# Turning u through HBM scratch instead of on TensorE, with h issued four tiles early

**Trace summary.** The page is one execution under the profiler, slowest core; times in us unless marked ns, Lnnn a source line. Parts: engine busy times, 40 slices in busy tenths (PEclk is TensorE's granted clock), DMA queues, the critical chain, the costliest instruction groups (busy, mean ns, idle before and its releaser), DMA issues.

```text
span 365.2 us, 11161 instructions
## 1 busy us (share of the span) xinstructions
PE 311.7 (85%) x4610; PEld 225.9 (62%) x4610; DVE 179.8 (49%) x291; ACT 158.5 (43%) x269; POOL 92.7 (25%) x220
## 2 busy tenths in 40 slices
PE   1476767869787678999987999999999999999995
PEld 1364555557575432342233788888888888888884
DVE  0445334555553228400146757667567567567440
ACT  1213231535354331140068466565565565665641
POOL 4131111122320000000039823324224224224230
PEclk9998578999998988999989999999999999999999
DMA  8969776999996998999940000100100100100101
GB/s 313 368 237 356 281 292 217 332 387 390 416 342 218 338 404 291 397 429 424 400 166 0 30 30 30 57 29 29 57 29 29 57 29 29 57 29 31 55 31 58
DMA packets 14617, 70.23 MB, mean 192 GB/s; under 512 B 1536, under 2 KB 1664, under 8 KB 12928
## 3 DMA queue, kind: packets, MB, share of 16 engines
q1 hardware_dynamic: 14592, 69.87, 50.1%
HBM read 63.58 MB, written 6.29 MB: 191 GB/s over the span
## 4 chain that ended last, share of the span: by engine, by line
PE 74%; issue 10%; DMA 6%; ACT 4%; DVE 3%; SPq 1%; POOL 0%; POOLq 0%; DVEq 0%; ACTq 0%
PE psum L870 35%; PE psum L886 6%; PE psum L614 6%; PE psum L648 5%; DMA w_in_sb<-in_w_in_dram 5%; PE psum L789 4%; PE psum L685 4%; PE psum L633 3%; PE psum L857 3%; PE psum L625 2%; DMA fixed<-in_fixed_dram 2%; PE psum L672 2%; PE psum L826 1%; PE psum L846 1%; DVE u_sb L601 1%
## 5 line engine op out<-in xcount | busy, mean ns | idle before, releaser
L870 PE MATMUL psum<-Wh,utH 128*128 128x512 f32 x192 | 77.0, 401 | 0.3 <-DVE utL L576 0.3
L870 PE MATMUL psum<-Wl,utH 128*128 128x512 f32 x192 | 75.0, 391 | 0.0
L870 PE MATMUL psum<-Wh,utL 128*128 128x512 f32 x192 | 74.8, 390 | 0.0
L576 DVE TENSOR_TENSOR utL<-psum,utH 128x512 fp32r<-128x512 f32 x48 | 33.1, 691 | 54.2 <-ACT utH L441 54.2
L432 ACT ACTIVATE e_sb<-psum,negmax 128x1024 f32<-128x1024 f32 x24 | 26.8, 1115 | 36.7 <-DVE negmax L585 32.8
L292 POOL COPY kW<-qk 128x1344 f32<-128x1344 f32 x16 | 20.9, 1308 | 80.5 <-DMA qk<-in_qk_dram 80.5
L870 PEld LDWEIGHTS psum<-Wl,utH 128*128 128x128 f32 x192 | 36.0, 188 | 7.7
L870 PEld LDWEIGHTS psum<-Wh,utH 128*128 128x128 f32 x192 | 36.1, 188 | 7.3 <-DVE utL L576 0.7
L870 PEld LDWEIGHTS psum<-Wh,utL 128*128 128x128 f32 x192 | 36.2, 188 | 6.7
L614 PE MATMUL psum<-kW,qk 64*32 64x64 f32 x1536 | 22.8, 260 | 14.9 <-DMA fixed<-in_fixed_dram 7.8
L463 DVE TENSOR_REDUCE nmax<-psum 128x12 f32<-128x768 f32 x16 | 15.3, 958 | 36.8 <-PE psum L614 36.8
(11 more groups left out here) (112 smaller groups left out, 438.6 us busy)
## 6 DMA issues: line engine op xcount, KB each, us to landing
qk<-in_qk_dram SPq DMA_DIRECT2D x16, 784.0 KB, 7.0
vW<-in_v_dram SPq DMA_DIRECT2D x16, 780.0 KB, 6.0
ring<-in_w_dram SPq DMA_DIRECT2D x24, 512.0 KB, 7.1
slot<-in_w_dram SPq DMA_DIRECT2D x6, 2048.0 KB, 11.4
ring<-in_w_dram SPq DMA_DIRECT2D x3, 2048.0 KB, 12.3
out_dram<-o_sb SPq DMA_DIRECT2D x24, 256.0 KB, 2.0
slot<-in_w_dram SPq DMA_DIRECT2D x2, 1024.0 KB, 11.6
w_in_sb<-in_w_in_dram SPq DMA_DIRECT2D x2, 1024.0 KB, 16.0
```

The lines of the kernel that those rows point to most:

```text
L576: dve.tensor_tensor(utL[:, pp, cs, :].rearrange("p c t -> p (c t)"), psum[:, 4 + half, :], utH[:, pp, cs, :].bitcast(F32).rearrange("p c t ...
L870: last = pe.matmul(psum[:, 6 + p, :], a[:, p, c, :], w[:, c, :], start=(c == 0 and a is utH and w is Wh), stop=(c == FC2 - 1 and w is Wl))
```

**Old kernel.**

| | before |
|---|---|
| time, median of 3 runs | 370.18 us (369.74 to 373.37) |
| the profiled execution's own time | 367.02 us |
| its span | 365.2 us |
| TensorE busy | 311.7 us (85%) |
| VectorE busy | 179.8 us (49%) |
| ScalarE busy | 158.5 us (43%) |
| GpSimd busy | 92.7 us (25%) |
| TensorE's mean granted clock | 0.952 |

**Computes.**

```python
h = x @ w_in                                  # 3072 x 1024
e = np.exp(h - h.max(-1))
solu = h * e / (e.sum(-1) + 1e-09)
mu, var = solu.mean(-1), solu.var(-1)
ln = (solu - mu) / np.sqrt(var + 1e-06) * g_ln
return ln @ w_out                             # 3072 x 512
```

**Modification.** From tile 5 (the sixth) on, VectorE transposes u in blocks of 32 x 32 into `blocks`, SyncE stores that to HBM scratch and reads it back in four transfers that bring the blocks to their places in `uT`. ScalarE and GpSimd split uT into utH and utL. h of tile i is issued in the step in which the products of tile i-4 are. Maxima, sums and scales have a column for each tile, and GpSimd computes scales for two tiles at a time. The preparation of w_out changes too: ScalarE makes Wh with the scaling in one instruction, VectorE makes Wl, and the first tile's products with Wl come after those with Wh. The first tiles are written out one by one.

```diff
 # SyncE
+            def bounce(k, p):
+                sp.wait_ge(turned, k - (BY_PE - 1))
+                wait(sp, ut_in[p], k * 32 - 32 * halved(p))
+                sp.dma_start(turned_dram[p], blocks[:, p, :]).then_inc(sent[p], 16)
+                sp.wait_ge(sent[p], k * 8 - (8 * halved(p) - 16))
+                if k >= BY_PE + 2:
+                    sp.wait_ge(lo_pool, k * 2 - (2 * BY_PE + 2))
+                for to in range(4):
+                    sp.dma_start(uT[to * 32:(to + 1) * 32, p],
+                                 turned_dram[p].rearrange("(q f) (to c) -> to f q c", q=4, to=4)[to])\
+                        .then_inc(ut_in[p], 16)
+            def tile(i, p):
+                pp = 1 - p
+                if has(i, 5):
+                    store(i - 5, pp)
+                if has(i, 1):
+                    bounce(i - 1, pp)
 # GpSimd
+            def low(k, p):
+                for half in range(2):
+                    cs = slice(4 * half, 4 * half + 4)
+                    pool.wait_ge(hi_done, k * 2 + (1 + half))
+                    pool.wait_ge(y_ready, k - 1)
+                    pool.tensor_tensor(utL[:, p, cs, :].rearrange("k c (q t) -> k c q t", q=4),
+                                       uT[:, p].rearrange("k q (c t) -> k c q t", c=FC2)[:, cs],
+                                       utH[:, p, cs, :].bitcast(F32).rearrange("k c (q t) -> k c q t", q=4),
+                                       ALU.subtract).then_inc(lo_pool, 1)
+            def tile(i, p):
+                pp = 1 - p
+                if has(i, -1):
+                    restage(i + 1)
+                if has(i, 3):
+                    low(i - 3, pp)
+                if i % 2 == 0 and has(i, 3):
+                    scales(i - 4)
 # ScalarE
-                    if c < W_ACT:
-                        act.activation(wraw[:, c, :], wraw[:, c, :], ACT.Copy, scale=g_sb[:, c:c + 1])\
-                            .then_inc(w_scaled_act, 1)
-                    act.activation(Wh[:, c, :], wraw[:, c, :], ACT.Copy).then_inc(w_high, 1)
+                    act.activation(Wh[:, c, :], wraw[:, c, :], ACT.Copy, scale=g_sb[:, c:c + 1]).then_inc(w_high, 1)
+            def high(k, p):
+                act.wait_ge(ut_in[p], k * 32 - (32 * halved(p) - 64))
+                act.wait_ge(y_ready, k - 1)
+                for half in range(2):
+                    cs = slice(4 * half, 4 * half + 4)
+                    act.activation(utH[:, p, cs, :].rearrange("k c (q t) -> k c q t", q=4),
+                                   uT[:, p].rearrange("k q (c t) -> k c q t", c=FC2)[:, cs], ACT.Copy)\
+                        .then_inc(hi_done, 1)
+            def tile(i, p):
+                pp = 1 - p
+                if has(i, 5):
+                    evacuate(i - 5, pp)
+                if has(i, 0):
+                    exps(i, p)
+                if has(i, 3):
+                    high(i - 3, pp)
+                if has(i, 1):
+                    squares(i - 1, pp)
 # VectorE
+            def w_lows(first, last):
+                for c in range(first, last):
+                    dve.wait_ge(w_high, c + 1)
+                    dve.scalar_tensor_tensor(out=Wl[:, c, :], in0=wraw[:, c, :], scalar=g_sb[:, c:c + 1],
+                                             in1=Wh[:, c, :].bitcast(F32), op0=ALU.mult, op1=ALU.subtract)\
+                        .then_inc(w_low, 1)
+            def turn(k, p):
+                dve.wait_ge(uc_ready, k + 1)
+                if k >= BY_PE + 2:
+                    dve.wait_ge(sent[p], k * 8 - 8 * halved(p))
+                dve.transpose(blocks[:, p, :].rearrange("f (to c t) -> f c to t", to=4, c=FC2),
+                              u_sb[:, p, :].rearrange("t (c to f) -> t c to f", c=FC2, to=4)).then_inc(turned, 1)
+            def tile(i, p):
+                pp = 1 - p
+                if has(i, 0):
+                    maxima(i, p)
+                if has(i, 1):
+                    turn(i - 1, pp)
+                if has(i, 0):
+                    weigh(i, p)
+                    centre(i, p)
 # TensorE
+            def tile(i, p):
+                if has(i, 0):
+                    hidden(i, p)
+                if has(i, 4):
+                    products(i - 4, p, 0)
+                    products(i - 4, p, 1)
```

More of the change, by code:

```diff
@@ L265, in _, with store @@
                     .then_inc(wout_in[h], 16)
[L267 to L272, removed]
+            def store(k, p):
+                sp.wait_ge(y_evac, k + 1)
+                sp.dma_start(out[bass.ds(k * P, P), :], o_sb[:, p, :]).then_inc(stored[p], 16)
+            def bounce(k, p):
[15 more added lines that the diff above has]
+                    bounce(i - 1, pp)
+            for k in range(3):
+                store(k, k % 2)
+            bounce(BY_PE, BY_PE % 2)
+            store(3, 1)
+            for k in (BY_PE + 1, BY_PE + 2):
+                bounce(k, k % 2)
+            for i in range(FIRST, OT + 5):
+                tile(i, i % 2)
             for p in range(2):
@@ L302, in _ @@
                 stage(i, i)
[L303 to L341, removed]
@@ L343, in _ @@
-            over_tiles(pool, tile)
+            for i in range(2, 5):
+                restage(i)
+            scales(0)
+            restage(5)
+            restage(6)
+            scales(2)
+            restage(7)
+            restage(8)
+            scales(4)
+            restage(FIRST)
+            low(BY_PE, BY_PE % 2)
+            for i in range(FIRST, OT + 5):
+                tile(i, i % 2)
         @block.scalar
@@ L424, in _ @@
                     .then_inc(m_high, 1)
[L425 to L451, removed]
@@ L453, in _, with exps, squares @@
-            over_tiles(act, tile)
+            prepare(2, 6)
+            def exps(i, p):
+                act.wait_ge(nm_ready, i + 1)
+                wait(act, u_done, i - 1)
+                act.activation(e_sb[:, p, :], psum[:, 2 * p:2 * p + 2, :].rearrange("p a b -> p (a b)"), ACT.Exp,
+                               bias=negmax[:, column(i)], accum_out=esum[:, column(i)]).then_inc(e_done, 1)
+            def squares(i, p):
+                act.wait_ge(uc_ready, i + 1)
+                wait(act, sq_done, i)
+                act.activation(junk[:], u_sb[:, p, :], ACT.Square, accum_out=ssq[:, column(i)]).then_inc(sq_done, 1)
@@ new lines, in evacuate @@
+            def evacuate(k, p):
+                act.wait_ge(y_ready, k + 1)
+                act.wait_ge(s_ready, k // 2 + 1)
+                wait(act, stored[p], k * 8 - 8 * p)
+                act.activation(o_sb[:, p, :], psum[:, 6 + p, :], ACT.Copy, scale=scale[:, column(k)]).then_inc(y_evac, 1)
+            def tile(i, p):
[8 more added lines that the diff above has]
+                    squares(i - 1, pp)
@@ new lines, in _ @@
+            exps(0, 0)
+            prepare(6, FC2)
+            high_of_turned(0)
+            exps(1, 1)
+            squares(0, 0)
+            exps(2, 0)
+            high_of_turned(1)
+            squares(1, 1)
+            exps(3, 1)
+            evacuate(0, 0)
+            high_of_turned(2)
+            squares(2, 0)
+            exps(4, 0)
+            squares(3, 1)
+            evacuate(1, 1)
+            high_of_turned(3)
+            exps(5, 1)
+            squares(4, 0)
+            exps(6, 0)
@@ L455, in _ @@
+            evacuate(2, 0)
+            high_of_turned(4)
+            squares(5, 1)
+            exps(7, 1)
+            squares(6, 0)
+            evacuate(3, 1)
+            high(5, 1)
+            exps(8, 0)
+            squares(7, 1)
+            for i in range(FIRST, OT + 5):
+                tile(i, i % 2)
         @block.vector
@@ L569, in _ @@
                                   ALU.subtract).then_inc(m_ready, 1)
[L571 to L578, removed]
@@ L580, in tile @@
-            def tile(i, p, h, t, y):
-                pp = 1 - p
[L582 to L596, removed]
-                if t:
-                    low(i, 1, pp)
-                if h:
-                    dve.wait_ge(mean_done, i + 1)
-                    dve.tensor_scalar(u_sb[:, p, :], u_sb[:, p, :], negmean[:, p, :], None, ALU.add)\
-                        .then_inc(uc_ready, 1)
@@ L604, in _, with low @@
-            over_tiles(dve, tile)
+            def w_lows(first, last):
[4 more added lines that the diff above has]
+                        .then_inc(w_low, 1)
+            def low(k):
+                for half in range(2):
+                    dve.wait_ge(hi_done, k * 2 + 1 + half)
+                    wait(dve, y_ready, k - 1)
+                    cs = slice(4 * half, 4 * half + 4)
+                    dve.tensor_tensor(utL[:, k % 2, cs, :].rearrange("p c t -> p (c t)"), psum[:, 4 + half, :],
+                                      utH[:, k % 2, cs, :].bitcast(F32).rearrange("p c t -> p (c t)"), ALU.subtract)\
+                        .then_inc(lo_done, 1)
@@ new lines, in _ @@
+            maxima(2, 0)
+            weigh(1, 1)
+            centre(1, 1)
```

(85 more changed lines are left out.)

148 lines of the change are left out of this document (91 added, 57 removed).

**Forecast.** The prediction took TensorE's issue to bound the last stage: 370.2 less 15.0 for the transposes of 19 tiles and 1 for the start gives 354 us, range 350 to 363.

**Effect.** The kernel now needs 3.5% less time.

| | before | after |
|---|---|---|
| time, median | 370.0 us (369.74 to 373.37) | 357.63 us (357.43 to 359.02) |
| ratio, with its 95% interval | | 0.9653 [0.9593, 0.9714] |
| last stage (first matmul for h to last product) | 171.3 us | 161.7 us |
| step of a tile in that stage | 6.79 us | 6.21 us |
| TensorE's own work in a step | 6.79 us | 5.89 us |

A forecast was written before the change was run, and what follows sets the result against it.

The forecast's parts named there:

- main term: Last stage: eight transposes of u leave TensorE for tiles 5 to 23, 19 x 0.79 = 15.0 us saved.
- TensorE's issue bounds the stage: Last stage, 24 tiles: TensorE runs without a gap, so a tile costs what it issues, together 6.7 us.
- What is added fits under a step of 5.9 us: Last stage: the work added to the other engines and SyncE must fit under 5.9 us a tile.
- the engines' sums of work: Last stage, per tile: VectorE stays near 5 us, GpSimd comes near 4.5 us, ScalarE keeps its work.
- SyncE's serial round: Last stage: send, wait, four reads, store; tightest chain, sending perhaps 3 to 3.5 us, issues another, against 5.9.
- The preparation of w_out by ScalarE and VectorE gains 1 us: Stage start: VectorE makes Wl instead of GpSimd, first products no longer wait piece by piece: about 1 us more.
- Four tiles of lead hide the latency: Last stage: four tiles of lead hide the latency itself of SyncE's sending and reading back; no size given.
- Slower, at 376 us, if SyncE takes 7 us or more a tile: Last stage: 1 KB pieces hold SyncE 7 us or more a tile, about 376 us; slower by over 1%: 0.11.

**Why the prediction was right in its main term and 3.6 us short.**

**TensorE's issue bounds the stage, so taking the eight transposes of a tile off it for 19 tiles pays: right, and more than said.** The forecast read 0.79 us a tile from the timeline, 15.0 us in all. With nothing else in the way, a step fell from 6.79 to 5.89 us, 0.90 a tile and 17.1 us for 19. The transposes also cost something beside their own time: in the kernel before, the second product behind them starts 0.31 us after the first, and the others 0.23. With the waits described below cut as well, the last stage took 154.9 us instead of 171.3.

**What is added fits under a step of 5.9 us: the step that failed, by 0.3 us a tile.** It held for the engines' sums of work, which were near the forecast's (the block transpose took 1.23 us, a subtraction on GpSimd 1.49, where 1.1 to 1.8 and 1.4 were estimated): with every engine's work still there and only the orders below changed, TensorE ran 5.89 us a step. It did not hold for two chains of waits, in which the engines and the transfers follow each other:

- SyncE's serial round (send a tile, wait until it has landed, issue its four reads, issue the store of another) was named as the tightest and put at 3 to 3.5 us for the send and 1 for the issues. It is 3.8 for the send, 1.8 for the four read issues and 0.5 for the store: 6.1 us, and 6.25 in the mean of the changed kernel's first profile, where some sends took up to 4.3. With the other chain cut and this one left, the kernel ran at 6.05 us a step.
- A loop that the forecast did not see, over two tiles: GpSimd subtracts, then makes the scales; ScalarE evicts o with the scale, then makes the exponential; VectorE makes u, centres it and takes the next maximum; ScalarE makes the next exponential and utH; GpSimd subtracts again. It takes 12.2 us for two tiles. With SyncE's wait for the send left out, so that the reads brought other data at the same cost, the steps were 6.06 us.

Two pairs of kernels show that it was these two. In a kernel in which SyncE had been given a lead by a stall at the start, moving the scales ahead of the subtractions took the steps from 6.08 to 5.89 us. In the changed kernel with the scales moved already, letting SyncE send before it stores, so that the store is issued while the send is under way, shortened its round to 5.5 us and took the steps from 6.05 to 5.93, all but one at 5.89.

That is the main cause of the difference to the forecast: 14 steps at 6.21 instead of 5.89 are 4.4 us, and at the end TensorE waited another 1.9 us (1.23, 0.21 and 0.46) for tiles that came back late from HBM. So 17.1 us were gained on TensorE and 6.3 given back to waits, which makes 10.8 us. The last stage became 9.7 us shorter in the profile these numbers are from, so 1.1 us are not accounted for (the later first product is 0.25 of them), and 11.5 us shorter in a second one, whose steps were 6.11. The tail behind it became 0.7 shorter. The rest of the 12.4 us is the varying part ahead of the stage: the two profiled executions compared here, 367.0 and 359.0 us, are only 8.0 apart, as in the second of them the stage began 2.4 us later.

**That 354 us came within 3.6 of the measured time is in part luck.** The transposes were worth 2.1 us more than the forecast gave them, which made up for a third of the 6.3 us of waits that it had put at nothing.

**The preparation of w_out by ScalarE and VectorE gains 1 us: not so.** Put into the kernel before alone, it made the last stage 2.6 us longer (173.9 instead of 171.3) in the one execution that was profiled, and the median time shows no gain. VectorE is the busy engine in the stage's first 10 us (busy for 9.8 us between 190 and 200 us in the kernel after, 5.8 before), and the pieces of Wl stand ahead of the maxima and of u. In the full change the loss is nearly gone, though its first product still comes 9.97 us after the stage's start instead of 9.72: there ScalarE makes utH of the first tile ahead of the second exponential, 7.5 us after the stage's start, and behind it, at 9.7 us, with the new preparation alone. The forecast compared what a piece costs GpSimd and VectorE, and not which of them the first tile waits for: in both kernels its first product waited for utL from VectorE and not for Wl.

**Four tiles of lead hide the latency: true only where the lead is there.** It was in the steady steps. At the end TensorE has no h left to issue and needs 5.45 us a tile, SyncE's rounds are still 6.1 to 6.4 us, and the last products started 6.5 us behind the issue of their tile's reads (341.75 to 348.28 us) instead of 7.8 in the steady steps. And in a kernel in which the read of the first such tile stood behind a store that waited for its eviction, TensorE stood still for 4.6 us.

**Slower, at 376 us, if SyncE takes 7 us or more a tile:** the mechanism was real, its size was 6.1. By these numbers a round above 6.79 us would have been needed to lose anything; no run had one.

**The order of the work mattered beside the transposes.** In the kernel before, with six of a tile's eight transposes left out, a step did not fall by 0.64 us, as at first, but by 0.41, to 6.38, since in its order ScalarE and VectorE wait for each other over that time. The change does away with that chain in two ways, as it moves the subtractions for utL from VectorE to GpSimd and issues h two tiles earlier; which of them opened the way to 5.89 was not tested.

A kernel with the scales ahead of the subtractions and the sends ahead of the stores takes 352.2 us: 6.6 us less than the changed kernel run beside it, and 0.9505 [0.9462, 0.9549] of the kernel before.

**What to carry to other kernels.**

When a bounding engine is relieved, add up every chain of waits that closes on itself in a step or in two, the DMA-issuing engine's own waits among them, and not only each engine's busy time: here all engines fitted under 5.89 us and two chains of 6.1 us a tile did not. Two chains of nearly the same length hide each other, so a cut that changes nothing isn't proof against its chain; look at what the waiting engine waits for after the cut, and cut both.

An engine that waits for a transfer of its own should issue its other transfers between the sending and the waiting (here the store: 5.5 us a round instead of 6.1). Writing the wait into the next step of the program does nothing if the order of the engine's instructions stays the same; so write that order out before and after such an edit. A stall early on can hide a slow chain for the rest of a kernel, since it gives the others a lead: equal steps prove a cut only if the engine's own round became shorter too. And a small result that another engine needs first (a scale) goes ahead of the long operations.

**What the runs showed of the hardware.**

- What an issue cost SyncE did not go by its size: four reads of 128 KB in runs of 1 KB took 1.74 us, 0.43 each, as much as the issue of a 256 KB store (0.43) and more than that of the 512 KB send (0.38).
- The same 256 KB store landed in 2.0 us with the DMA engines at 0.10, in 3.1 with them at 0.55 to 0.68 and the send right behind it, and in 3.7 right behind the send. With as many bytes moved, but SyncE not waiting for its send to land, it landed in 2.2. So the share alone does not say how long a transfer takes.
- GpSimd's subtraction took 1.28 us a half at the end, where VectorE did nothing, and 1.49 in the steady steps. The Trainium skill, "GPSIMD Engine Reference", in its table of the engine's properties, says that GpSimd's SBUF interfaces are shared with VectorE and contend with its instructions that have two SBUF inputs or run in a 2-port mode; the runs agree with a slowing by 16%, but none of them takes VectorE's instructions away alone to show that it is this (ScalarE and the DMA engines had less to do at the end, too).
- A stop of TensorE of 2.2 us with gaps around it (the kernel before with the new preparation of w_out alone) was followed, a microsecond after work had begun again, by some 6 us at half clock; in the kernel after, TensorE waited 1.3 and 1.2 us ahead of its first product and kept its full clock. Stops of 4.5 and 4.6 us in the middle of full work were followed at once by 3.4 and some 5.5 us at half clock (0.54 granted from 240 to 242 us behind the first), which made the steps with them 6.4 and 7.6 us longer.
